# Loops written out, POOL rounds the first MLP's high halves, one ACT evacuation over two PSUM banks, and new orders on ACT, DVE and TensorE

### What is the reference?

```python
# attention: q, k, v, a_re, a_im are (4, 8, 768, 48)
mag = np.sqrt(a_re * a_re + a_im * a_im)
scale = np.minimum(mag, 0.999) / (mag + 1e-06)
for t in range(S):
    ...                       # S = S * (a_re + i a_im) * scale + k v
    y[:, :, t] = np.einsum('bhd,bhde->bhe', q[:, :, t], S_re)
# first MLP, then second
r = np.maximum(x @ w_in, 0.0);  x = (r * r) @ w_out
g = x @ w_gate;  out = (g / (1 + np.exp(-g)) * (x @ w_val)) @ w_out2
```

### What was edited?

There are four parts.

1. **Straight programs.** Every `Fori` of every engine (attention and MLP1, and MLP2) becomes a Python `for`: the same instructions, written out.
2. **POOL rounds.** `ghi` is no longer the third instruction of `relu2` on ACT but a `tensor_copy` on POOL, just ahead of the subtraction; 128 instructions move.
3. **One evacuation.** The eight PSUM banks are one tensor, and `evac_Q` and `evac_K` are each one ACT instruction over two neighbouring banks (1024 elements a row in place of twice 512). K's halves go to banks 2 and 3 in this order; `QTev` and `KTev` count one a chunk. `transposes_K` no longer waits for `QTev` in its middle; the `Dn` transposes wait for the whole of Q's evacuation.
4. **Orders.** On TensorE the three scores stand ahead of `gate_sums`, one more work stands ahead of `scores32`, one more work between `scores64` and `phase_sums` takes the place of two behind it, `outputs` follows `phase_sums` at once, two works stand between `outputs` and `state`, and one between `transposes_Q` and `transposes_K`. ACT and DVE are laid out to fit.

```diff
-            with pe.Fori(2, NU - 1) as u:
+            for u in range(2, NU - 1):
                 unit(u)
...
-            def low(base, j):
-
+            def high_low(base, j):
+
+                pool.wait_ge(mlp1["g"], base + j + 1)
+                pool.wait_ge(mlp1["out"], max(base + j + 1 - GR, 0))
+                pool.tensor_copy(ghi[:, j % GR, :], rg[:, j % 2, :]).then_inc(mlp1["hi"], 1)
                 pool.wait_ge(mlp1["hi"], base + j + 1)
...
-                for i in range(2):
-                    act.wait_ge(ev["pQT"], 2 * n - 1 + i)
-                    act.activation(QT0[:, 4 * i:4 * i + 4, :], four(i, KR), ACT.Copy).then_inc(ev["QTev"], 1)
+                act.wait_ge(ev["pQT"], 2 * n)
+                act.activation(pairs(QT0), bank_all[0:KR, 0:2, :], ACT.Copy).then_inc(ev["QTev"], 1)
...
                 act.activation(rg[:, j % 2, :], rg[:, j % 2, :], ACT.Square).then_inc(mlp1["g"], 1)
-                act.wait_ge(mlp1["g"], base + j + 1)
-                act.wait_ge(mlp1["out"], floor0(base + j + 1 - GR))
-                act.activation(ghi[:, j % GR, :], rg[:, j % 2, :], ACT.Copy).then_inc(mlp1["hi"], 1)
...
                 pe.wait_ge(ev["Kn"], n)
-                pe.wait_ge(ev["yev"], n - 1)
+                pe.wait_ge(ev["sadd"], n - 1)
                 for i in range(2):
                     if i:
-                        pe.wait_ge(ev["sadd"], n - 1)
-                        pe.wait_ge(ev["QTev"], 2 * n - 1)
+                        pe.wait_ge(ev["yev"], n - 1)
...
                 for i in range(2):
-                    pe.wait_ge(ev["QTev"], 2 * n - 1 + i)
+                    pe.wait_ge(ev["QTev"], n)
...
-                    works(ci, (0, 1, 2, 3), *flags)
-                    if nxt:
-                        gate_sums(n + 1)
+                    works(ci, (0, 1, 2), *flags)
                     scores_mid(n)
                     scores8(n)
                     scores16(n)
                     if nxt:
+                        gate_sums(n + 1)
+                    works(ci, (3,), *flags)
+                    if nxt:
                         block_sums(n + 1)
-                    works(ci, (4, 5), *flags)
+                    works(ci, (4, 5, 6), *flags)
                     scores32(n)
                     scores64(n)
-                    works(ci, (6,), *flags)
+                    works(ci, (7,), *flags)
                     if nxt:
                         phase_sums(n + 1)
-                    works(ci, (7, 8), *flags)
                     outputs(n, ci, u)
+                    works(ci, (8, 9), *flags)
                     state(n, ci)
-                    works(ci, (9, 10), *flags)
                     if nxt:
                         transposes_Q(n + 1)
+                    works(ci, (10,), *flags)
+                    if nxt:
                         transposes_K(n + 1)
```

More of the change, by code:

```diff
@@ L123, in sem @@
             return top.enter_context(nc.semaphore(name))
-        banks = [top.enter_context(nc.psum_tensor(f"bank{i}", [P, 512], F32)) for i in range(8)]
+        bank_all = top.enter_context(nc.psum_tensor("bank", [P, 8, 512], F32))
+        banks = [bank_all[:, i, :] for i in range(8)]
         ident = sbuf(top, "ident", [P, P])[:, :]
@@ L403, in _ @@
             unit(1, 1, 1, False)
-            with sp.Fori(1, B - 1) as b:
+            for b in range(1, B - 1):
                 unit(b * 2, b + 1, 0)
@@ L436, in _ @@
             load2(3)
-            with sp.Fori(1, NU - 3) as u:
+            for u in range(1, NU - 3):
                 store2(u)
@@ L574, in evac_K @@
                 act.wait_ge(ev["sc64"], 2 * (n - 1))
-                for i in range(2):
-                    act.wait_ge(ev["pKT"], 2 * n - 1 + i)
-                    act.activation(KT0[:, 4 * i:4 * i + 4, :], four(3 - i, KR), ACT.Copy).then_inc(ev["KTev"], 1)
+                act.wait_ge(ev["pKT"], 2 * n)
+                act.activation(pairs(KT0), bank_all[0:KR, 2:4, :], ACT.Copy).then_inc(ev["KTev"], 1)
             def evac_D(n):
@@ L665, in unit @@
                     pieces = [] if has_head else IN_CHUNK[ci]
-                    works(ci, (0,), *flags)
                     if nxt:
                         high_gates(n + 1)
+                        signs(n + 1)
+                    works(ci, (0,), *flags)
+                    for i in pieces[0:1]:
+                        weight1(i)
                     works(ci, (1,), *flags)
@@ L671, in unit @@
                         inverse(n + 1)
-                    for i in pieces[0:1]:
-                        weight1(i)
-                    if nxt:
-                        signs(n + 1)
+                    works(ci, (2,), *flags)
                     if has_head and ci == 0:
@@ L732, in _ @@
             unit(1, False)
-            with act.Fori(2, NU - 1) as u:
+            for u in range(2, NU - 1):
                 unit(u)
@@ L790, in _ @@
             unit2(1, 1)
-            with act.Fori(1, NU // 2 - 1) as i:
+            for i in range(1, NU // 2 - 1):
                 unit2(i * 2, 0)
@@ L1028, in unit @@
                         weight1(i)
+                    decay_state(n)
+                    for i in pieces[2:3]:
+                        weight1(i)
                     if has_next or ci < CPU - 2:
                         msq(n + 2)
[L1031 removed]
                     if nxt:
@@ L1064, in _ @@
             unit(1, False)
-            with dve.Fori(2, NU - 1) as u:
+            for u in range(2, NU - 1):
                 unit(u)
@@ L1119, in _ @@
             unit2(1, 1)
-            with dve.Fori(1, NU // 2 - 1) as i:
+            for i in range(1, NU // 2 - 1):
                 unit2(i * 2, 0)
@@ L1409, in _ @@
             unit2(1, 1)
-            with pe.Fori(1, NU // 2 - 1) as i:
+            for i in range(1, NU // 2 - 1):
                 unit2(i * 2, 0)
```

78 lines of the change are left out of this document (37 added, 41 removed).

### What did one profiled run look like?

How to read it: one execution, slowest core, us unless ns; L and a number is a source line. 1 busy time by engine, 2 the same in 40 slices (tenths; PEclk the granted TensorE clock), 3 DMA queues, 4 the chain that set the end, 5 groups by cost and what they waited for, 6 DMA issues and landing times.

```text
span 1311.7 us, 28009 instructions
## 1 busy us (share of the span) xinstructions
PE 1198.7 (91%) x11158; PEld 1137.7 (87%) x11158; DVE 704.0 (54%) x1154; ACT 752.1 (57%) x1473; POOL 161.6 (12%) x139
## 2 busy tenths in 40 slices
PE   2677999998998998997999998999999999999998
PEld 1566888897897887887888898999999999999998
DVE  4898777676776776776778730153322222222222
ACT  5767888786886886886888745642122212222221
POOL 1000222121121221221222122200000000000000
PEclk9966999998998998998999999999999999999999
DMA  4331111211211111111111102230101001010000
GB/s 137 117 98 55 37 39 55 74 42 34 65 49 35 57 54 38 55 55 38 55 54 52 37 26 93 82 115 18 37 0 37 19 18 36 0 36 1 19 19 19
DMA packets 42147, 62.72 MB, mean 48 GB/s; under 512 B 3120, under 2 KB 37680, under 8 KB 41648
## 3 DMA queue, kind: packets, MB, share of 16 engines
q1 hardware_dynamic: 42032, 61.01, 14.9%
HBM read 46.84 MB, written 14.16 MB: 47 GB/s over the span
## 4 chain that ended last, share of the span: by engine, by line
PE 64%; DVE 15%; ACT 13%; issue 7%; ACTq 0%; DVEq 0%
PE bank L1348 8%; PE bank L1346 8%; PE bank L1347 8%; PE bank L1369 4%; PE bank L1367 4%; PE bank L1365 4%; PE bank L1263 3%; PE bank L1276 3%; PE bank L1264 3%; PE bank L1265 3%; PE bank L1278 3%; PE bank L1280 3%; DVE AT L947 2%; PE bank L1199 2%; DVE KA L928 2%
## 5 line engine op out<-in xcount | busy, mean ns | idle before, releaser
L457 POOL TENSOR_TENSOR glo<-rg,ghi 128x384 fp32r<-128x384 f32 x128 | 158.2, 1236 | 684.4 <-ACT ghi L634 684.4
L1082 DVE TENSOR_TENSOR prod<-bank,silu 128x384 f32<-128x384 f32 x96 | 53.5, 557 | 285.2 <-PE bank L1348 269.0
L750 ACT ACTIVATE silu<-bank 128x384 f32<-128x384 f32 x84 | 41.4, 493 | 280.9 <-PE bank L1348 280.9
L1263 PE MATMUL bank<-xhi,win_hi 128*128 128x384 f32 x384 | 137.8, 359 | 24.6 <-issue 19.4
L1276 PE MATMUL bank<-ghi,wout_hi 128*128 128x384 f32 x384 | 132.9, 346 | 0.0
L1264 PE MATMUL bank<-xlo,win_hi 128*128 128x384 f32 x384 | 132.4, 345 | 0.0
L1265 PE MATMUL bank<-xhi,win_lo 128*128 128x384 f32 x384 | 132.4, 345 | 0.0
L1278 PE MATMUL bank<-glo,wout_hi 128*128 128x384 f32 x384 | 129.0, 336 | 0.0
L1280 PE MATMUL bank<-ghi,wout_lo 128*128 128x384 f32 x384 | 128.9, 336 | 0.0
L1263 PEld LDWEIGHTS bank<-xhi,win_hi 128*128 128x128 f32 x384 | 74.7, 194 | 31.1 <-issue 25.4
L628 ACT ACTIVATE rg<-bank 128x384 f32<-128x384 f32 x128 | 63.0, 492 | 62.4 <-PE bank L1265 61.4
(11 more groups left out here) (161 smaller groups left out, 3073.1 us busy)
## 6 DMA issues: line engine op xcount, KB each, us to landing
gates_sb<-in_gates SPq DMA_DIRECT2D x48, 192.0 KB, 2.5
qk_sb<-in_qk SPq DMA_DIRECT2D x24, 384.0 KB, 3.2
v_sb<-in_v SPq DMA_DIRECT2D x24, 192.0 KB, 3.2
xT_scratch<-yT SPq DMA_DIRECT2D x48, 96.0 KB, 2.5
xin<-xT_scratch SPq DMA_DIRECT2D x8, 576.0 KB, 4.1
y1T_scratch<-y1s SPq DMA_DIRECT2D x8, 576.0 KB, 3.5
x<-y1T_scratch SPq DMA_DIRECT2D x8, 576.0 KB, 4.0
out<-o_sb SPq DMA_DIRECT2D x8, 576.0 KB, 3.0
```

The costliest lines, as they stand in the source:

```text
L457: pool.tensor_tensor(glo[:, j % GR, :], rg[:, j % 2, :], ghi[:, j % GR, :].bitcast(F32), ALU.subtract)\
L1263: nc.tensor.matmul(banks[4][:, 0:UT], win_hi[:, k, c], xhi[:, k, :], start=k == 0, stop=False)
```

### How fast was the old version?

| | |
|---|---|
| median of 3 runs | 1313.42 us |
| the profiled execution | 1313.47 us, of which 1311.7 us are the span from the first to the last instruction |
| TensorE | busy 91% of the span |
| ACT, DVE, POOL | 57%, 54%, 12% |
| mean granted TensorE clock | 0.966 of full speed |

### What was predicted before the run?

TensorE, busy 91%, was taken as the bound, losing time at four loop turns and in small waits. From 1313.47 us, -29.6 - 11 - 4.4 - 4 - 1.7 + 1 = -49.7 gave 1264 us, range 1256 to 1274 (chance 0.58).

### Faster or slower?

The edit saved 3.7% of the run time.

The changed kernel takes 1266.21 us (median, 1264.29 to 1270.33) where the one before takes 1314.36 (1312.84 to 1319.12): a ratio of 0.9632 [0.9597, 0.9667]. The forecast was 1264. The profiled execution took 1266.21 us itself, with a span of 1264.4.

What follows compares the result with a forecast made beforehand.

Steps and rivals of the forecast that it cites:

- The edges: Attention loop's four turns on TensorE: writing them out saves stall and lowered clock, 4 x 7.4 = -29.6 us.
- MLP2's edge: Back edge of MLP2's loop between its units 3 and 4: costs nothing, so writing it out gives 0.
- The orders: TensorE's small waits in attention: reordering saves 11 us in units 3 to 6, 4.4 in unit 2, 4 in 1, 1.7 in 7.
- POOL: Rounding cast moved to POOL: more POOL instructions hold DVE up more often, 1 us in all allowed where that reaches TensorE.
- What stays of the waits: TensorE's waits in units 3 to 6: 2.2 us a unit stay of 4.95, Q's evacuation 1.8 of them.
- One evacuation: Merged Q evacuation on ACT: near 0.95 us against 1.06, about 0.1 gained a time; early release of Q's first half lost.
- The small terms: Per-stretch gains: unit 1 -4 us, units 3 to 6 -29.6 and -11, unit 0 and MLP1 alone 0.
- The orders give nothing: Rival, chance 0.18: TensorE's waits only change places, each chunk keeps its 1.5 us, only loop turns are won: 1284 us.
- Straight programs stall as well: Rival, chance 0.05: long written-out TensorE code stalls too, each of four unit borders still costing 7.4 us: 1294 us.
- POOL holds DVE up: Rival, chance 0.03: DVE's two-input instructions wait for POOL's casts and DVE bounds every chunk; at 2 us a cast, 1354 us.
- All is covered: Rival, chance 0.16: ACT's relief closes the last waits too, units fall to about their busy times, -66 us: 1248 us.

Runs made afterwards that it cites:

- the kernel with halves: The changed kernel with Q and K evacuated by two ACT instructions each again, first Dn transposes waiting for Q's first half only: 1264.02 us, ratio 0.9623.

### Why was the prediction right, and where it was not?

**The edges** (-29.6). Right in cause and size: straight programs alone gave -31.1 us, 1.5 more than forecast, which is within the spread of runs; in units 3 to 6 they gave -29.8 (396.8 to 367.0). The single turn measured 6.1 to 6.8 us rather than 7.4 when put back into the kernel after. MLP2's edge gave 0, as the earlier trace rows had it: MLP2 takes 463.3 to 463.4 us in every kernel.

**The orders** (-11 - 4.4 - 4 - 1.7) **and POOL** (+1). The sum of both was right: from the straight programs to the kernel after it is -16.3 us by the medians (1282.5 to 1266.2), to the kernel with halves -18.5; the forecast was -20. The way it was divided was wrong. The four straight kernels with evacuations in halves side by side (median us, ratio to the kernel before of the same session):

| | orders of before | new orders |
|---|---|---|
| `ghi` rounded on ACT | 1282.5, 0.9755 | 1278.0, 0.9734 |
| `ghi` rounded on POOL | 1284.2, 0.9754 | 1264.0, 0.9623 |

The orders alone give 3 us (by the ratios; 4.5 by the medians), which their intervals, [0.9734, 0.9777] and [0.9711, 0.9757], do not tell from nothing; POOL's cast alone gives nothing, both together 17 to 18. Some 14 to 16 us belong to neither. The cleanest view is units 3 to 6, which repeat to 0.2 us: they take 367.0 us with the straight programs alone, 366.8 with the new orders, 367.4 with POOL's cast and 358.1 with both, so 9 us of the gain are there and all of them are joint. The rest lies ahead of unit 3 and behind unit 6, where the traces differ too much from each other to divide it (unit 0 alone takes 80.6 to 84.3 us in five kernels whose programs are the same there).

Each cell ends on another engine: new orders make DVE's work early but leave ACT late (outputs, `rg`, Q); POOL's cast makes ACT early but holds DVE up by 17.7 us over 12 chunks, in front of the `KB` for which TensorE waits. Under the new orders the cast costs DVE only 7.7 us (270.0 to 277.7 over 12 chunks) and no wait for DVE shows with it but the 0.3 us for `Qn`. The failed step is the one that books -21 to the orders and +1 to POOL's cast. ACT's relief was said to pay "only through waits that ACT ends", and I counted those waits by the kernel before, in which the ones for `rg` and in front of `outputs` do not show; DVE's being "held up more often" was allowed 1 us, without asking in front of which instruction. I priced the moves one at a time where their price is one of both. The sum came out right, as I read it, because the chains to Q's evacuation and to `outputs` had been worked out with the relief in them, under the heading of orders. That DVE's delays make the `KB` wait and ACT's lateness the others is read from the traces of the four kernels; the single delays were not varied one by one, nor were the orders of the three engines. One term was in the wrong place: the 1.7 us by which unit 2 was longer than a unit without its edge (a `KB` wait of up to 2.1 us) were booked to the orders, but straight programs alone already bring unit 2 from 93.5 to 91.8 us. In that trace unit 1 is 2.3 us longer instead, so that the end of unit 2 stands where it did.

**What stays of the waits.** 2.5 us a unit, forecast 2.2. For Q's evacuation the sum was right and the places were not: single gaps of 0.38 to 0.40, 1.08 to 1.12 and 0.47 us in the three chunks, forecast 0.7, 0.3 and 0.8. The forecasts for the three chunks were off by 0.3, 0.8 and 0.3 us, one way and the other, and nearly evened out; that part of the accuracy was luck. `outputs` waits 0.25 in the second chunk, forecast 0.4; the 0.27 for `Qn` was not forecast.

**One evacuation** ("about 0.1 us a time" gained, early release lost, together near 0). 1.00 us against 1.06. By the medians its cost is 2.2 us with everything else of after (not to be told from 0), 3.4 with the rounding on ACT, some 11 with the old orders. In units 3 to 6 it costs 0.1 us in each of the first two cases (358.2 against 358.1, 366.9 against 366.8) and 3.9 in the last (371.3 against 367.4). So its term was right for this change, and would have been wrong with the old orders; why it costs more there was not followed beyond the Q wait.

**The small terms.** Unit 1 gave 2.0 of 4 and units 3 to 6 38.6 of 40.6. Unit 0 and the part ahead of it gave 2.7 that I had put at 0; that is within what this part differs by from trace to trace, at a granted clock of 0.56 to 0.83 in unit 0. MLP1 alone cost 2.7 through the clock. These last two cancel, which is luck; in all the span fell by 47.3 us where 49.7 were forecast.

**The rivals.** "The orders give nothing" (1284) is about what each of the two moves does alone (1278.0 for the orders, 1284.2 for the cast). "Straight programs stall as well" is refuted: no stall of that kind in any straight kernel. "POOL holds DVE up" is true as a mechanism and harmless as a price here: even a doubled cast costs 5.8 us. "All is covered" (1248) isn't reached by any kernel.

### What carries over to other kernels?

When two moves each relieve one of two engines that alternate in being last, neither alone need show the gain: price them together, and test them together before dropping one. An order of instructions is laid out for one set of loads; after any load is moved to another engine, read TensorE's waits again, and look at what is queued behind the engine's own waits before a step is put earlier. Where TensorE waits on "issue" at the end of a loop turn, write out its program first; the loops of ACT, DVE and SyncE cost nothing here.

### What did the runs show that I had not expected?

- A turn of the attention loop costs TensorE a stall of 3.8 to 5.2 us, one of MLP2's loop nothing; ACT's, DVE's and SyncE's turns of the same loop cost nothing that shows.
- POOL and DVE keep each other waiting: a scaling of 0.68 us on DVE took 1.50, a subtraction of 0.56 took 1.06; POOL's cast takes 0.5 us at the shortest and up to 1.56, its subtraction 1.0 and up to 4.3.
- Around one and the same stall of 3.8 us the granted clock stayed at 1.2 GHz for 3.4, 10.2 or 13.7 us from kernel to kernel, which makes MLP1 alone up to 3.9 us longer. The runs of one kernel differ by 1.5 to 8.4 us; with one trace a kernel it is not shown how much of that this explains.
